# Delta-rule attention with two mixing layers: the identity moves from a product of its own into the stationary tile of the triangular update

### What does this kernel compute?

```python
def _attn_ref(q, k, v, beta):             # B, H, S, D = 4, 8, 768, 48
    k_n = k / (np.linalg.norm(k, axis=-1, keepdims=True) + 1e-06)
    state = np.zeros((B, H, D, D))
    for t in range(S):
        kt, vt, bt = k_n[:, :, t], v[:, :, t], beta[:, :, t, None]
        y[:, :, t] = np.einsum('bhd,bhde->bhe', q[:, :, t], state)
        v_old = np.einsum('bhde,bhd->bhe', state, kt)
        state = state + bt[:, :, :, None] * np.einsum('bhd,bhe->bhde', kt, vt - v_old)
    return y
# x: y with the heads side by side (B, 768, 384); then two layers:
#   theta = x @ w_theta;  u = x + w_tok_r @ (x cos theta) + w_tok_i @ (x sin theta)
#   x = u + relu(u @ w_ch);  x + relu(layernorm(x) * g @ w_ch1) @ w_ch2
```

### What does the change do?

`zt` of a level is 128 x 8 x 128, used as the stationary operand; the eviction of Z writes the first half of each pair of blocks of columns, and the second halves were set to zero once. Now the second halves are set to the identity once, on VectorE, by a copy for each level from the f16 identity. The update of `trit` at each level drops its separate product of the identity with the moving operand, and the first head's product starts the accumulation.

```diff
                 dst, src = compact(bank_tt, lv), second_half(trit[o % RING], lv)
-                mm(dst, ident16[:, :], src, start=True, stop=False)
                 for h in range(H):
-                    x = mm(dst[:, h], zt[lv][:, h, :], src[:, h], start=False, stop=(h == H - 1))
+                    x = mm(dst[:, h], zt[lv][:, h, :], src[:, h], start=(h == 0), stop=(h == H - 1))
                 x.then_inc(tt_mm, 1)
...
                     for lv, x in enumerate(zt):
-                        v.memset(second_half(x, lv), 0.0).then_inc(pads, 1)
+                        m = 2 << lv
+                        one = ident16[:, :].rearrange("p (k two j) -> p k two j", two=2, j=m)[:, :, 1, :]
+                        v.tensor_copy(second_half(x, lv), one.unsqueeze(1).to_broadcast([P, H, P // (2 * m), m]))\
+                            .then_inc(pads, 1)
```

### What did one profiled run look like?

The page is one execution under the profiler, slowest core; times in us unless marked ns, Lnnn a source line. Parts: engine busy times, 40 slices in busy tenths (PEclk is TensorE's granted clock), DMA queues, the critical chain, the costliest instruction groups (busy, mean ns, idle before and its releaser), DMA issues.

```text
span 1084.2 us, 27924 instructions
## 1 busy us (share of the span) xinstructions
PE 917.6 (85%) x10912; PEld 853.3 (79%) x10912; DVE 683.9 (63%) x1056; ACT 525.2 (48%) x897; POOL 541.4 (50%) x449
## 2 busy tenths in 40 slices
PE   2568787778777878768979899898999999999998
PEld 2457666667566757658979889798999999999998
DVE  6668999799979999879581744815522423423331
ACT  3467787678767878765341323314322322222220
POOL 5557877687868787546452423425324224133110
PEclk9879999899989999999999999999999999999999
DMA  8011212111211113023101020116011011010000
GB/s 284 2 33 38 59 35 61 34 54 39 61 33 41 52 55 110 17 67 124 45 30 59 7 80 0 57 52 218 8 37 45 7 36 44 7 36 22 8 15 22
DMA packets 36908, 55.13 MB, mean 51 GB/s; under 512 B 6464, under 2 KB 33344, under 8 KB 36800
## 3 DMA queue, kind: packets, MB, share of 16 engines
q1 hardware_dynamic: 36800, 53.59, 15.2%
HBM read 39.42 MB, written 14.16 MB: 49 GB/s over the span
## 4 chain that ended last, share of the span: by engine, by line
PE 46%; DVE 17%; issue 17%; POOL 15%; ACT 3%; DMA 0%; POOLq 0%; DVEq 0%; SPq 0%; ACTq 0%
PE bank L828 13%; PE bank L829 13%; PE bank L830 13%; POOL alo L1780 4%; POOL nat L1771 3%; DVE r L1257 3%; POOL beta_mask L1755 2%; POOL ksq L1750 2%; DVE turns L1253 1%; POOL ub_t L1787 1%; POOL nat L1774 1%; DVE z L1265 1%; DVE r L1255 1%; DVE turns L1251 1%; DVE zt L1071 1%
## 5 line engine op out<-in xcount | busy, mean ns | idle before, releaser
L1780 POOL TENSOR_TENSOR alo<-wfull,ahi 128x512 f16<-128x512 f32 x96 | 112.0, 1170 | 8.3 <-ACT ahi L1435 7.6
L1071 DVE TENSOR_TENSOR zt<-bank,const 128x512 f16<-128x512 f32 x144 | 98.9, 687 | 25.8 <-PE bank L655 23.6
L1384 DVE SCALAR_TENSOR_TENSOR h_lo<-bank,h_hi 128x384 fp32r<-128x384 f32 x96 | 53.2, 557 | 95.2 <-ACT h_hi L1701 95.2
L828 PE MATMUL bank<-w_hi,h_hi 128*128 128x384 f32 x288 | 97.4, 338 | 6.4 <-ACT h_hi L1701 6.4
L1435 ACT ACTIVATE trit<-bank 128x512 f16<-128x512 f32 x144 | 85.6, 594 | 32.7 <-PE bank L684 29.3
L828 PE MATMUL bank<-xn_hi,w_hi 128*128 128x384 f32 x288 | 97.4, 338 | 3.6 <-issue 2.6
L828 PE MATMUL bank<-wtok,z 128*128 128x384 f32 x288 | 97.6, 339 | 2.8 <-DVE z L1265 2.8
L1701 ACT ACTIVATE h_hi<-bank 128x384 fp32r<-128x384 f32 x96 | 47.2, 492 | 103.6 <-PE bank L830 103.6
L829 PE MATMUL bank<-xn_lo,w_hi 128*128 128x384 f32 x288 | 97.0, 337 | 0.0
L830 PE MATMUL bank<-xn_hi,w_lo 128*128 128x384 f32 x288 | 96.9, 336 | 0.0
L829 PE MATMUL bank<-wtok,z 128*128 128x384 f32 x288 | 96.8, 336 | 0.0
(11 more groups left out here) (175 smaller groups left out, 2928.8 us busy)
## 6 DMA issues: line engine op xcount, KB each, us to landing
kq<-k_tokens SPq DMA_DIRECT2D x24, 192.0 KB, 2.4
kq<-q_tokens SPq DMA_DIRECT2D x24, 192.0 KB, 2.5
vall<-v_tokens SPq DMA_DIRECT2D x4, 1152.0 KB, 11.9
vraw<-v_tokens SPq DMA_DIRECT2D x24, 192.0 KB, 2.8
x_attention<-y_t SPq DMA_DIRECT2D x24, 192.0 KB, 1.9
xn<-x_attention SPq DMA_DIRECT2D x4, 1152.0 KB, 5.7
x_second<-ut SPq DMA_DIRECT2D x24, 192.0 KB, 1.9
x<-x_second SPq DMA_DIRECT2D x8, 576.0 KB, 3.8
```

The source lines that it names most:

```text
L828: mm(dst, ah, bh, start=(start and k == 0), stop=False)
L1071: v.tensor_tensor(first_half(zt[lv], lv), compact(bank_z, lv), mask, ALU.mult).then_inc(z_sb, 1)
L1384: v.scalar_tensor_tensor(h_lo[:, f, :], banks[2 + f % 3][:, 0:TB], 0.0, h_hi[:, f, :].bitcast(F32), ALU.max, ALU.subtract).then_inc(hlo_ok, 1)
L1780: g_.tensor_tensor(alo[o % RING][part], wfull[u % 2][:, :, :], ahi[o % RING][part], ALU.subtract)\
```

### How fast was the old version?

| | before |
|---|---|
| median of 3 runs | 1086.84 us (1084.16 to 1087.44) |
| the profiled execution (its own time is its span) | 1084.2 us |
| PE busy over the span | 917.6 us, 10912 matmuls |
| DVE busy | 683.9 us |
| ACT busy | 525.2 us |
| POOL busy | 541.4 us |
| 100 to 150 us: PE, DVE, ACT, POOL busy | 40.20, 46.86, 40.54, 39.82 us |
| granted TensorE clock, 100 to 150 us; 200 to 250 us | 0.99; 0.93 of full speed |

### What was expected?

It took VectorE to set the steady loop (busy 46.9 us of 50, TensorE 40.2). Gains of 2.9 us less about 1.0 us for the copies summed to -1.9 us; it predicted 1084.8 us, range 1080.5 to 1087.6.

### What happened to the run time?

Change in run time: +0.68%.

| | before | after |
|---|---|---|
| median | 1086.84 us (1084.16 to 1088.48, 5 runs) | 1095.04 us (1091.18 to 1096.31, 5 runs) |
| ratio | | 1.0068, 95% interval 1.0046 to 1.0089 |
| profiled execution | 1084.2 us | 1090.3 us |
| matmuls | 10912 | 10768 |
| granted TensorE clock, mean of the execution | 0.975 | 0.951 |

A forecast was written before the change was run, and what follows sets the result against it.

The forecast's parts named there:

- I give the steady chunks nothing: Steady loop chunks, delta-rule stage: 0 us gained, as Z products wait for VectorE and the identity product fits under the eviction.
- The back edges, 1.3 us for two: Loop's jump: last identity product 0.2 us, slow level 0 behind it some 0.4 us; two back edges give 1.3 us.
- The copies, +1.0 us: Prologue, VectorE: six copies replace memsets of 1.64 us in all, likelier 0.45 us each; about +1.0 us.
- The strongest way to slower: Prologue: copies take 1.28 us each, 7.7 us instead of 1.64, nothing hides it, gains halve; ends near 1091.4 us.
- The way to more gain: Each chunk: VectorE's waits for Z products shrink by 0.2 us; some 4 us more gain, near 1081 us.
- Prologue, restart and last update: Gains: half-clock prologue levels 0.8 us, restart behind the maximum's reduction 0.6 us, last update before the final solve 0.2 us.

### Why the kernel became slower

**The main cause.** The removed identity products had kept TensorE at its full clock in the steady chunks of the loop, but for two falls in one of three traces. (A chunk is counted from one output eviction to the next; the steady ones are those without a back edge, the jump from the loop's end to its start.) Without the products the granted clock fell to its lower level, 1.2 instead of 2.4 GHz, in several of them (mean clock of 100 to 450 us 0.94 instead of 0.98). There the Z and T products, on which VectorE waits, took 0.6 us a group for 0.4, and the chunk up to 19.6 us for 17.4 or 17.6. Fifteen steady chunks took 262.2 us in each of three traces of the kernel before and 266.7 and 268.0 us in two of the change: +4.5 and +5.8 us.

With the product put back in the old place and its result thrown away the kernel took 1088.9 us against 1087.65 us before; with it put back in the loop alone 1089.74 us, where the change took 1094.23 us and the kernel before 1087.42 us on the same chip. As many columns put ahead of the Z products, where they serve nothing, brought the clock to 0.99 and the time to 1089.22 us; 64 columns there, in the same order with the same waits, left the clock at 0.94 and the steady chunks at 266.6 us; over ten executions each the mean clock was 0.972 to 0.980 with the many columns and 0.953 to 0.969 with the few. So it is how busy TensorE is kept that counts, not its order and not the identity in `zt`. Whether the work itself holds the clock or the pauses that it shortens, the runs do not part.

The five runs of the change show it once more: with a mean clock of 0.961 one took 1091.18 us, with 0.951 1092.13 us, with 0.944 to 0.948 1095.04 to 1096.31 us.

The Trainium skill, page "TensorE: Matmul & The Clock Gate", section "What's actually happening", says that "the default state is throttled, and activity releases the throttle". The runs agree: added work raised the clock of that stretch from 0.94 to 0.98 and 0.99.

**The forecast.** It said 1084.8 us, within 1080.5 to 1087.6 us, likeliest no change; measured were 1095.04 us. (Its own sum, 1.9 us under 1086.84 us, gives 1084.9 us.) Point by point:

- *"I give the steady chunks nothing", since the identity product fits under a VectorE eviction.* This is the step that failed: the term put at nothing measured +4.5 and +5.8 us in two traces. At the full clock it is right to 0.02 us: such chunks took 17.4 and 17.6 us before and after. But it took the clock for given, and no term and no rival of the forecast had the clock fall. The forecast looked at where the product ended, not at what else it did; the 0.99 that it had for the steady stretch was held up by work that was about to go.
- *The back edges, 1.3 us for two.* Right in kind and too small: the chunk with the back edge went from between 21.4 and 22.2 us, in three traces, to between 20.5 and 20.6 us, in two; that is 2.6 us for both by the means of the traces (43.69 and 41.12 us). More went than the removed product's own time: in the first pair of traces VectorE's wait for level 1's Z alone shrank from 0.98 to 0.17 us, and those Z products ran at the full clock again (0.40 us for 0.64).
- *The copies, +1.0 us.* They took 0.33 us each, 0.31 us more than the memsets in all.
- *The strongest way to slower, costly copies, near 1091.4 us.* The time came out on that side, but not by this: the copies stand as well in the kernel with the product put back, at 1088.9 us.
- *The way to more gain, VectorE waiting less for the Z products in each chunk, near 1081 us.* In the chunks where the clock fell it waited longer, in one of them by 0.55 us at level 1 and by 0.26 us at level 5.
- *Prologue, restart and last update, 1.6 us of gain together.* Not to be seen: chunk 0 was stored at 77.1, 79.2 and 79.8 us before and at 79.5 and 77.6 us after, so the prologue varies by more than the term.

**What the sum is.** By the means of the traces (three of before, two of the change) the span grew by 5.1 us: 5.2 us in the steady chunks, less 2.6 us at the back edges, 0.2 us up to the third chunk, 1.5 us in the last four (73.7 and 75.2 us), 0.8 us behind them. So the loop as a whole grew by 2.6 us. The medians differ by 6.8 to 8.2 us, which the traces do not wholly explain: with the product put back in the loop alone 0.25% was left. The share of the ends of the stage stays open: with the product put back outside the loop alone the kernel still took 1092.44 us, and the interval of its ratio (1.0029 to 1.0071) overlaps that of the change (1.0043 to 1.0084).

### What carries over to other kernels?

Before taking work from TensorE that is off the critical path, look at the granted clock of the stretch and at how full TensorE is there: where other products do lie on the path, the work may be what keeps them quick. Read the durations of one and the same group of matmuls before and after; 0.6 us for 0.4 is the clock, whatever the page's busy shares say. And where the clock wanders, one trace of the kernel before is one sample: its ends were 2 to 3 us quicker than two later ones, and only the steady chunks agreed, to 0.03 us.

### What was not expected of the hardware?

The clock fell although TensorE was busy for most of the time and never idle for long. Windows of the steady chunk ahead of a fall: before, the same chunk with the product, then after, then the stretch at the lower clock:

```profile
130.75:148.33 17.58, 14.22 (x334) 12.12 (x331) 16.49 (x27) 14.00 (x25) 14.07 (x13) 1.00 0.17 49
```

```profile
133.09:150.67 17.58, 13.29 (x325) 11.52 (x323) 16.49 (x27) 14.03 (x25) 14.25 (x13) 1.00 0.17 49
...
152.70:156.10 3.40, 3.12 (x50) 2.77 (x47) 2.15 (x5) 1.47 (x3) 1.99 (x2) 0.52 0.76 227
```

The records show 13.29 us busy of 17.58 instead of 14.22. The two longest pauses of PE in a chunk are waits for VectorE. Their waits from 100 to 450 us (us in total, times, longest us), before, after, and with 512 columns ahead of Z:

```profile
PE bank L635 <- DVE trit L1064: 21.0, 18, 1.5
PE bank L698 <- DVE s_lo L1114: 19.8, 14, 1.5
```

```profile
PE bank L635 <- DVE trit L1063: 26.1, 19, 1.7
PE bank L697 <- DVE s_lo L1113: 22.2, 14, 1.6
```

```profile
PE bank L635 <- DVE trit L1064: 26.0, 19, 1.7
PE bank L698 <- DVE s_lo L1114: 17.2, 14, 1.2
```

The kernel before has the same two pauses in each chunk, but they are 0.2 us shorter: 1.17 and 1.41 us in the mean against 1.37 and 1.59 us after. With 512 columns ahead of Z, at a clock of 0.99, they are 1.37 and 1.23 us; with 64 columns there, at 0.94, 1.37 and 1.55 us. So more work came with less pause in every kernel, and which of the two held the clock stays open. The Trainium skill, page "TensorE: Matmul & The Clock Gate", section "HAM oscillation — how this bites in real kernels", ties the fall to idle gaps between bursts of matmuls. The trace agrees that stalls take the clock: it fell behind the 3.4 us at the back edge, and in the steady chunk behind pauses of at most 1.6 us, each 0.2 us longer than before.

A fall need not cost anything. In the second trace of the kernel before the clock fell in two steady chunks as well; the stretches of one, with the clock at 0.64 and 0.51:

```profile
164.00:166.00 2.00, 1.70 (x32) 1.70 (x33) 1.17 (x3) 0.82 (x1) 2.00 (x3) 0.64 0.00 0
166.00:168.00 2.00, 2.00 (x35) 1.72 (x32) 1.67 (x4) 1.29 (x4) 2.00 (x2) 0.51 0.03 8
```

The chunk that ends there took 17.41 us and the next one 17.59 us, as at the full clock. So the product made falls rare in steady chunks and did not rule them out; what makes one fall cost time and another not, the runs do not settle.
